# Attention, routed experts and MLP on one core: slab loads moved from GpSimd to SyncE, key copies, splits and logits reordered

**Profile.** One profiled execution on the slowest core, in us unless ns is written; L12 is line 12 of the kernel. 1 busy time (PEld: TensorE's weight loads), 2 busy tenths in 40 slices (PEclk: granted clock), 3 DMA queues, 4 the chain that ended last, 5 costly groups with the idle time before them and its releaser, 6 DMA issues.

```text
span 688.0 us, 11277 instructions
## 1 busy us (share of the span) xinstructions
PE 649.3 (94%) x3380; PEld 542.1 (79%) x3380; DVE 473.4 (69%) x944; ACT 405.9 (59%) x762; POOL 164.1 (24%) x206
## 2 busy tenths in 40 slices
PE   5996997989699999999999999999999999999997
PEld 4686887987588787888888888888888888888885
DVE  6874655556666975144114468999989899898886
ACT  6674755653546775154235267776666666666664
POOL 3669869516110003221012202000020000110000
PEclk9998999889899999999999999999999999999999
DMA  8859788729856995357115501000110000010001
GB/s 294 245 117 238 174 206 202 204 70 339 300 216 241 349 361 180 47 170 265 58 62 174 193 18 61 1 16 16 31 61 2 3 14 1 15 48 0 1 1 61
DMA packets 56714, 86.93 MB, mean 126 GB/s; under 512 B 32632, under 2 KB 32648, under 8 KB 55504
## 3 DMA queue, kind: packets, MB, share of 16 engines
q1 hardware_dynamic: 48608, 61.77, 29.6%
q0 software_dynamic: 7600, 24.41, 10.7%
q10 hardware_dynamic: 448, 0.02, 0.0%
HBM read 63.50 MB, written 13.74 MB: 112 GB/s over the span
## 4 chain that ended last, share of the span: by engine, by line
PE 76%; DMA 9%; DVE 4%; ACT 3%; POOL 3%; SPq 2%; issue 2%; DVEq 0%; ACTq 0%; POOLq 0%
PE bank L1781 20%; PE bank L1796 18%; PE bank L1744 11%; PE bank L1723 11%; PE bank L1496 7%; DMA raw_late<-in_moe_w_dram 4%; PE bank L1570 2%; DVE weights L1243 2%; ACT weights L883 2%; PE bank L1596 2%; SPq L422 1%; DMA raw_early<-in_moe_w_dram 1%; DMA kraw<-in_k_dram 1%; PE bank L1619 1%; PE bank L1598 1%
## 5 line engine op out<-in xcount | busy, mean ns | idle before, releaser
L1781 PE MATMUL bank<-X2T,weights 128*128 128x512 f32 x576 | 143.1, 397 | 0.0
L1796 PE MATMUL bank<-weights,G 128*128 128x512 f32 x576 | 139.3, 391 | 1.8 <-DVE G L1243 1.8
L1796 PEld LDWEIGHTS bank<-weights,G 128*128 128x128 f32 x576 | 108.0, 188 | 26.4 <-DVE G L1243 2.6
L1781 PEld LDWEIGHTS bank<-X2T,weights 128*128 128x128 f32 x576 | 107.7, 188 | 24.9
L1723 PE MATMUL bank<-weights,XT 128*128 (+1 forms) x432 | 110.6, 406 | 4.8 <-DVE XT L1243 4.8
L1744 PE MATMUL bank<-weights,HT 128*128 (+1 forms) x456 | 111.2, 398 | 1.8 <-DVE HT L1243 1.8
L1744 PEld LDWEIGHTS bank<-weights,HT 128*128 128x128 f32 x456 | 84.2, 188 | 21.6 <-issue 2.5
L1723 PEld LDWEIGHTS bank<-weights,XT 128*128 128x128 f32 x432 | 81.2, 192 | 24.7 <-issue 5.3
L935 ACT ACTIVATE qd<-bank,coef 128x512 f32<-128x512 f32 x48 | 33.1, 689 | 75.6 <-PE bank L1781 75.5
L1243 DVE TENSOR_TENSOR HT<-bank,HT 128x512 fp32r<-128x512 f32 x38 | 24.6, 686 | 72.2 <-ACT HT L963 68.8
L835 ACT ACTIVATE es<-es,nmx 128x182 f32<-128x182 f32 x96 | 42.7, 445 | 41.1 <-DVE nmx L1127 41.0
(11 more groups left out here) (240 smaller groups left out, 1112.5 us busy)
## 6 DMA issues: line engine op xcount, KB each, us to landing
raw_early<-in_moe_w_dram SPq DMA_DIRECT2D x14, 1024.0 KB, 6.3
raw_late<-in_moe_w_dram SPq DMA_DIRECT2D x14, 1024.0 KB, 9.3
KWs<-KW SPq DMA_DIRECT2D x48, 182.0 KB, 3.9
y_in_order<-yo POOLq DMA_DIRECT2D x19, 256.0 KB, 3.8
xg<-x_by_slot POOLq DMA_DIRECT2D x18, 256.0 KB, 5.6
x_all<-in_moe_w_dram POOLq DMA_DIRECT2D x8, 512.0 KB, 5.5
qraw<-in_q_dram SPq DMA_DIRECT2D x12, 256.0 KB, 5.5
VA<-in_v_dram SPq DMA_DIRECT2D x20, 104.0 KB
```

The source lines that it names most:

```text
L1781: last = T_.matmul(bank[6 + f % 2][:, :], W[:, 0, wa, kc * F2 + f * P:kc * F2 + (f + 1) * P], X2T[c % 2][:, xa, kc * C_TOK:(kc + 1) * C_TO ...
L1796: last = T_.matmul(bank[tt][:, :], G[:, f % 2, ga, tt * P:(tt + 1) * P], W[:, 1, wa, f * DM:(f + 1) * DM], start=(f == 0 and n_ == 0), sto ...
```

**Starting point.**

- time, median of 3 runs: 684.55 us (682.8 to 686.22)
- profiled execution, its own time: 689.5 us
- span of its profile: 688.0 us
- PE busy: 649.3 us (94%)
- DVE busy: 473.4 us (69%)
- ACT busy: 405.9 us (59%)
- POOL busy: 164.1 us (24%)
- chain of waits, share of PE / DMA / DVE / ACT / POOL: 76% / 9% / 4% / 3% / 3%
- idle time of PE ahead of the scores, ended by KWs: 9.5 us in 3 waits, longest 5.7
- idle time of PE ahead of the first expert products, ended by XT: 4.8 us in 2 waits, longest 4.2

**Task.**

```python
k_sum = k.reshape(B, H, nb, block, D).max(axis=3)        # block 32
v_sum = v.reshape(B, H, nb, block, D).mean(axis=3)
scores_l = scale * np.matmul(q, k.transpose(0, 1, 3, 2))  # masked to |i - j| < 16
scores_s = scale * np.einsum('bhsd,bhnd->bhsn', q, k_sum) + np.log(block)
a = softmax(np.concatenate([scores_l_m, scores_s], axis=-1))
x = np.matmul(a, v_all)                                   # 1536 rows x 512
...
logits = xn @ en.T / tau                                  # x and expert_emb normed
expert_idx = np.argmax(logits, axis=1)
for e in range(E):                                        # w1[e] 512x1024, w2[e] 1024x512
    out[mask] = gate_w[mask, None] * (np.maximum(x[mask] @ w1[e], 0.0) @ w2[e])
...
h = x @ w_in                                              # 512 x 2048
g = P(h) / (Q(h) + 1e-06)
return g @ w_out
```

**Change tried.** The eight loads of the slab are issued by SyncE in its loop over the tiles. POOL copies the first half of tile 3's keys ahead of the third value sums, splits one part of the slab per tile in tiles 3 to 10, and scatters tiles 0 to 5 in two groups of three. The rank and the slot of tile 9 (the tenth) come two units sooner; the logits of tile 10 (the eleventh) come on DVE behind the scaling of the last rows. On TensorE three warming products stand ahead of the last transposes, and a second group of three is gone. The second expert's chunk 1 is split ahead of the first tile's relu, and its chunks 2 and 3 ahead of those of the third expert.

```diff
@@ -451,6 +451,21 @@
                 sp.dma_start(KWs[0:D, r, h0:h0 + 4, :].bitcast(F32), KW[D:P, r, h0:h0 + 4, :].bitcast(F32)).then_inc(kws_in[r][half], 16)
                 sp.dma_start(KWs[D:P, r, h0:h0 + 4, :].bitcast(F32), KW[0:D, r, h0:h0 + 4, :].bitcast(F32)).then_inc(kws_in[r][half], 16)
 
+            def load_raw(j):
+                c, half = divmod(j, 2)
+                if j >= 2:
+                    sp.wait_ge(w0_ready, j - 1)
+                else:
+                    sp.wait_ge(ks_mm, 1)
+                if c < 2:
+                    dst = raw0[half].rearrange("p (k f) -> p k f", f=F)
+                    src = w1_v[0, :, c * HALFK + half:c * HALFK + half + 1, :]
+                else:
+                    at = (c - 2) * HALFF + half * HALFF // 2
+                    dst = raw0[half].rearrange("p (k f) -> p k f", f=DM)
+                    src = w2_v[0, :, at:at + HALFF // 2, :]
+                sp.dma_start(dst, src).then_inc(raw0_in[half], 16)
+
             load_k(0)
             load_k(1)
             load_k(2)
@@ -479,6 +494,11 @@
                 if T + 2 < NT:
                     load_q(T + 2)
                 load_v(T)
+                if T == 2:
+                    load_raw(0)
+                    load_raw(1)
+                if 2 <= T - 1 < 2 * CHUNKS:
+                    load_raw(T - 1)
                 if T == 4:
                     store_means(2)
                 if T % TB < 2 and T >= TB:
@@ -487,10 +507,8 @@
             sp.wait_ge(scattered, 16 * (NT - 2))
             sp.dma_start(xg[0], xs[0:P, :]).then_inc(x0_in, 16)
             sp.wait_ge(pv_mm, UNITS)
-            def load_half(e, half, first=False):
+            def load_half(e, half):
                 for c in range(half * PER, (half + 1) * PER):
-                    if first and c == 1:
-                        sp.wait_ge(x0_in, 16)
                     sp.wait_ge(half_ready[half], (e - 1) * PER + c % PER + 1)
                     sp.dma_start(raw_tile(c, F if c < 2 else DM), expert_chunk(e, c)).then_inc(raw_in[c], 16)
 
@@ -499,7 +517,7 @@
                     sp.wait_ge(half_ready[half], (E - 1) * PER + c % PER + 1)
                     sp.dma_start(raw[c], win_v[:, c, :]).then_inc(raw_in[c], 16)
 
-            load_half(1, 0, True)
+            load_half(1, 0)
             sp.wait_ge(bx_mm, 1)
             sp.wait_ge(scattered, 16 * NT)
             sp.wait_ge(ss_done, NT)
@@ -538,23 +556,6 @@
 
             link(G_.memset(ident[:, :], 0.0))
             keep_where(ident[:, :], ALU.not_equal, 0, [[-1, P]], 1, 1.0).then_inc(ident_ready, 1)
-
-            def load_raw(j):
-                c, half = divmod(j, 2)
-                if j >= 2:
-                    pool.wait_ge(w0_ready, j - 1)
-                elif j == 1:
-                    pool.wait_ge(en_ready, 1)
-                else:
-                    pool.wait_ge(ks_mm, KG)
-                if c < 2:
-                    dst = raw0[half].rearrange("p (k f) -> p k f", f=F)
-                    src = w1_v[0, :, c * HALFK + half:c * HALFK + half + 1, :]
-                else:
-                    at = (c - 2) * HALFF + half * HALFF // 2
-                    dst = raw0[half].rearrange("p (k f) -> p k f", f=DM)
-                    src = w2_v[0, :, at:at + HALFF // 2, :]
-                pool.dma_start(dst, src).then_inc(raw0_in[half], 16)
 
             loc = mask[:, :, NSUM:KEYS]
             out_of = MASKED / SCALE
@@ -617,8 +618,6 @@
                 pool.wait_ge(hi0_done, j + 1)
                 G_.tensor_tensor(dst[:, LO, :], raw0[j % 2], dst[:, HI, :].bitcast(F32), ALU.subtract)\
                   .then_inc(w0_ready, 1)
-                if j + 2 < 2 * CHUNKS:
-                    load_raw(j + 2)
 
             split_q(0)
             windows(0, 0)
@@ -648,12 +647,10 @@
                          allow_small_or_imprecise_dtypes=True))
             link(G_.memset(tri[:, :, :], 1.0))
             keep_where(tri[:, :, :], ALU.is_ge, 0, [[1, E], [-1, E]], 0, 0.0).then_inc(consts_ready, 1)
+            windows(3, 0)
             mean_v(2)
-            load_raw(0)
-            load_raw(1)
-
-            SPLITS = {3: (0,), 4: (1,), 5: (2,), 6: (3,), 7: (4,), 8: (5, 6), 9: (7,)}
-            SCATTERS = {6: (0,), 7: (1,), 10: (2, 3), 11: (4, 5)}
+
+            SCATTERS = {10: (0, 1, 2), 11: (3, 4, 5)}
             def scatter(T):
                 pool.wait_ge(slot_ready, T + 1)
                 pool.wait_ge(x_done, T + 1)
@@ -669,14 +666,15 @@
                                       in_=VA[:, 0, :], in_offset=None).then_inc(done, 16)
 
             for T in range(3, NT):
-                windows(T, 0)
+                if T > 3:
+                    windows(T, 0)
                 windows(T, 1)
                 if T + 1 < NT:
                     split_q(T + 1)
+                if T - 3 < 2 * CHUNKS:
+                    split_slab0(T - 3)
                 for t in SCATTERS.get(T, ()):
                     scatter(t)
-                for j in SPLITS.get(T, ()):
-                    split_slab0(j)
             G_.iota(iota_row[:, :], pattern=[[1, P]], base=0, channel_multiplier=0,
                     allow_small_or_imprecise_dtypes=True).then_inc(row_ready, 1)
             for T in range(NT - 6, NT - 1):
@@ -995,21 +993,22 @@
                 for half in range(2):
                     act.wait_ge(ht_mm, half + 2)
                     A_.copy(HT[:, HI, half * BANK:(half + 1) * BANK], bank[2 + half][:, :]).then_inc(ht_hi, 1)
-                split_hi(0, 1, 1)
+                split_hi(0, 1, 2)
                 x_hi(1)
+                split_hi(0, 1, 3)
                 new1, e1, other1 = after
                 with act.If(new1):
                     split_hi(e1, other1, 0)
-                    split_hi(e1, other1, 1)
                 relu(1)
                 x_hi(2)
-                split_hi(0, 1, 2)
-                split_hi(0, 1, 3)
+                with act.If(new1):
+                    split_hi(e1, other1, 1)
                 act.wait_ge(g2_mm, 2)
                 A_.copy(yo[:, :], bank[5][:, :]).then_inc(y_sb, 1)
 
             x_hi(0)
             split_hi(0, 1, 0)
+            split_hi(0, 1, 1)
             relu(0, (0,))
             act.wait_ge(tab_ready, 1)
             here = tile_at(1)
@@ -1213,9 +1212,7 @@
                     make_x(u // 4 - 1)
                 if u == UNITS - 1:
                     chosen(NT - 3, bank[0])
-                if u == UNITS + 2:
-                    dve.wait_ge(lg_mm, NT - 1)
-                    place(NT - 3)
+                if u == LOOPS - 1:
                     make_logits(NT - 2)
                     best(NT - 2, bank[1])
                     chosen(NT - 2, bank[0])
@@ -1227,6 +1224,8 @@
                     make_logits(T)
                 if u % 2 == 0 and 2 <= u < UNITS + 2:
                     copy_pt(u - 2)
+                if u == UNITS:
+                    place(NT - 3)
                 if u in (1, 2):
                     wide_max(2, (u - 1) * ROW // 4, ROW // 4, ROW // 2)
                 if u == 3:
@@ -1456,19 +1455,20 @@
                     dve.wait_ge(ht_hi, half + 1)
                     cols = slice(half * BANK, (half + 1) * BANK)
                     lo_of(HT[:, LO, cols], bank[2 + half][:, :], HT[:, HI, cols]).then_inc(ht_lo, 1)
-                split_lo(0, 1, 1)
+                split_lo(0, 1, 2)
                 x_lo(1)
+                split_lo(0, 1, 3)
                 counts()
                 rows_in_order()
                 new1, e1, other1 = after
                 with dve.If(new1):
                     split_lo(e1, other1, 0)
+                x_lo(2)
+                with dve.If(new1):
                     split_lo(e1, other1, 1)
-                x_lo(2)
-                split_lo(0, 1, 2)
-                split_lo(0, 1, 3)
 
             split_lo(0, 1, 0)
+            split_lo(0, 1, 1)
             dve.wait_ge(tab_ready, 1)
             here = tile_at(1)
             first_tile(here)
@@ -1664,6 +1664,8 @@
                         wait_qs(pe, min(2 * T + 5, STACKS - 1))
                         ranks(T - 1)
                     logits(T)
+                if u == UNITS:
+                    ranks(NT - 3)
                 if u < UNITS:
                     scores(u)
                 if u % 4 == 3 and (u + 3) // 2 < STACKS:
@@ -1677,12 +1679,12 @@
                 if u % 4 == 0 and u >= 8:
                     x_columns((u - 8) // 4)
                 if u == UNITS + 1:
-                    ranks(NT - 3)
+                    pe.wait_ge(slot_ready, NT - 2)
                     logits(NT - 2)
                 if u == LOOPS - 1:
                     pe.wait_ge(w0_ready, 2 * CHUNKS)
+                    keep_warm(bank[3], 3)
                     x_columns(NT - 1)
-                    keep_warm(bank[3], 3)
                     ranks(NT - 2)
 
             def first_rows(T):
```

**After the run.** Run time stayed within half a per cent, down by 0.41%.

| | before | changed |
|---|---|---|
| median, 22 runs each | 687.0 us | 684.56 us |
| ratio to before | | 0.9959 (95%: 0.9940 to 0.9978) |
| profiled execution, its own time | 689.5 us | 682.29 us |
| span, mean granted clock | 688.0 us, 0.98 | 680.8 us, 0.987 |
| idle time of TensorE (span less busy) | 38.7 us | 34.6 us |

The ratio gives a gain of 0.41% of 687.0 us, that is 2.8 us (the two medians are 2.4 us apart); 10.5 us were forecast. The longer series puts the kernel before at 687.0 us, not at the 684.55 us of its first three runs. So the profiles differ by 7.2 us, more than the kernels do.

The account below looks back on a forecast made before the run. TensorE, busy for 383 of the last 388 us, sets the end, so only the first 190 us can shorten. Terms 4.5 + 2 + 0.5 + 1.5 + 2.5 + 1 - 1.5 = 10.5 us give 674 us, from 667 to 684.

Parts of the forecast that it names:

- Wait at 53 to 60 us: Tile 3's scores wait for swapped key copies; copying the first half ahead of the value sums gains 4.5 us.
- Idle time of 84 to 118 us: TensorE idle in attention: one split per tile without POOL's loads gains 2 us at 114-118, 0.5 us at 84-100.
- The cost of slab loads ahead of the swaps: In attention, slab loads of 512 KB ahead of the swaps in one queue may cost 1.5 us.
- the strong counter-case: Slab loads waiting for POOL's splits delay eight swaps 2 us each: 16 us against 12 gained, about 689 us; slower 0.09.
- The end of attention: Behind attention, one keep-warm group of about 1.5 us goes, the other fills idle 1.43 us: about 1.5 us gained.
- The wait for XT: Behind attention TensorE waits 4.19 us behind a DVE split; moving that split behind XT removes 2.5 us.
- The clock: Less idle time on TensorE keeps the granted clock up (0.69 in 53-60 us, 0.89 in 114-118): 1 us gained.

Follow-up runs that it names:

- attention part alone: Kernel before plus SyncE slab loads, tile 3's first key copies ahead of value sums, one split per tile, scatters in two threes; ratio 1.0025, median 689.99 us.
- expert part alone: Kernel before plus only the new order of the second expert's splits and its chunk 1 loaded without waiting for stored rows; ratio 0.9984, median 687.99 us.

**Why the prediction was wrong in its size.**

The forecast was 10.5 us (674 us, counted from the 684.55 us of three runs); the change gained 2.8 us by the ratio of 22 runs each (medians 684.56 and 687.0 us). Two profiles of the changed kernel are drawn on: the first of a span of 695.9 us at a mean clock of 0.966, the second of 680.8 us at 0.987. The kernel before has one, of 688.0 us at 0.980. "Tile 8" and so on are the marks at which TensorE transposes that tile's finished attention rows; a lead is how much sooner a kernel reaches a mark than the kernel before.

The main cause: the change does free TensorE's time in attention, 8.6 us up to tile 8 in the second profile, and then loses 6.7 us of it between tiles 8 and 10, because it also gathers six scatters at tiles 10 and 11, right ahead of two more. The prediction had no term for the scatters. From the transposes of tile 8 to those of tile 10:

| kernel | tile 8 to 9 | tile 9 to 10 | lead at tile 8 | lead at tile 10 |
|---|---|---|---|---|
| before | 8.2 us | 7.4 us | | |
| changed, scatters 3 + 3 at tiles 10, 11 (first profile) | 12.6 us | 13.5 us | 10.9 us | 0.5 us |
| the same (second profile) | 12.7 us | 9.6 us | 8.6 us | 1.9 us |
| attention part alone, 3 + 3 | 12.4 us | 11.6 us | 8.9 us | 0.5 us |
| changed, all six at tile 11, behind the last key copies | 13.4 us | 8.2 us | 5.0 us | -1.0 us |
| expert part alone, scatters as before | 9.8 us | 7.2 us | 2.8 us | 1.4 us |
| changed, scatters as before (1, 1, 2, 2) | 10.2 us | 8.6 us | 9.5 us | 6.3 us |
| changed, one scatter per tile | 8.7 us | 8.2 us | 3.9 us | 2.6 us |

Each row is one profiled execution. In the four with six scatters gathered at tiles 10 and 11 or at 11 alone, 12.4 to 13.4 us pass between tiles 8 and 9; in the four without, 8.2 to 10.2 us. Only the place of the scatters differs between the changed kernel and the last two. Put back as before, they leave 6.3 us of lead at tile 10 instead of 0.5 to 1.9. With one scatter per tile the ratio to the kernel before 0.9959 (0.9940 to 0.9978) became 0.9863 (0.9825 to 0.9901).

The small lead of that kernel at tile 8 isn't the scatters' doing alone: its profile has a wait of 3.32 us for key copies at 65 us, before the first scatter. The kernel with all six at tile 11 has the same wait, although it does the same as the changed kernel until some 119 us: its lead at tile 7 is 3.5 us, where the two profiles of the changed kernel have 9.4 and 7.0. So a single lead varies by some 6 us with one and the same code; the steps from tile 8 to tile 10 are the finding. Nor is the gain in time as well measured as the hole: another series of four runs of the unedited changed kernel had 0.9886 (0.9827 to 0.9945).

That the scatters stand ahead of the last key copies is not the reason: with all six behind them the hole stayed at 13.4 us. And that attention runs ahead is not it either: with the scatters put back the lead at tile 8 was 9.5 us, and the step to tile 9 10.2 us.

The loss is idle time and the lower clock that followed it. From tile 8 to tile 10 TensorE was idle for 0.4 us before and for 4.7 us in the second profile, and its busy time rose from 15.2 to 17.6 us (granted clock 0.98 and then 0.85, 1.00 before). In the first profile the same stretch had 3.6 us idle and 22.4 us busy, with the clock at 0.50 from tile 9 to 10; in the attention part alone 3.7 and 20.3 us, with 0.56 there.

How the scatters do it is not settled. What came late is shown: TensorE's signals for finished work. In the second profile DVE stood still for 3.6 us until signals came whose products TensorE's timeline has 3 to 4 us earlier, with DMA busy for 0.97 of 126 to 130 us. The longest stretch of 117 to 140 us without a signal of TensorE, though three or more of its groups had ended by its timeline, was 4.3 us there, 3.4 us in the first profile, 5.0 us with the attention part alone, 3.0 us with all six at tile 11, 2.9 us with the scatters put back, 1.5 us with one per tile, and there was none of over 1 us in the kernel before. The expert part alone had one of 3.2 us with the scatters as before, so the count of scatters is not all of it. The scatters go out through POOL's queue, and keys, values and queries through SyncE's. The Trainium skill ("DMA: Bandwidth & Descriptors", section "Issuing engines are not separate DMA queues") says that transfers started by different engines run on the same 16 DMA engines and interleave there. The DMA share near 1 with both queues filled agrees, but no run shows that this, and not some other thing that the burst blocks, is the way.

Point by point, as the prediction put it:

- Wait at 53 to 60 us, 4.5 us to be gained by copying the first half of tile 3's keys ahead of the value sums: the mechanism held, the size varies. The wait of 5.75 us is gone, and a new one of 2.48 us stands ahead of later scores at 63 us; at tile 2's transposes the lead is 3.9 us. In the two profiles whose wait at 65 us was 3.32 us, with the same code up to there, it is 1.9 and 1.7 us.
- Idle time of 84 to 118 us, 2.5 us from one split per tile and loads by SyncE: too low. The lead rose by 4.7 us more from tile 2 to tile 8 in the second profile (3.9 to 8.6), of which 3.7 us are idle time (6.9 us before, 3.2 changed); by 6.8 in the first (4.1 to 10.9), and by 3.1 with all six scatters at tile 11. (The prediction counted three slab splits between the key copies of 101.9 and 113.1 us in the kernel before; two stand there.)
- The cost of slab loads ahead of the swaps, 1.5 us, and the strong counter-case, each of eight swaps 2 us late: neither came. TensorE's waits for swapped key copies (KWs) were 5.6 us in 3 waits against 9.5 us in 3 before; without the one at 53 to 63 us, 3.1 us in 2 against 3.8 us in 2.
- The end of attention, 1.5 us from the keep-warm groups: about 1 us. Tiles 10 to 11 took 4.1 us instead of 4.7. From there to the first expert product 8.5 us passed with the whole change and 8.6 us with the attention part alone, which kept both groups, against 10.6 us before; but at clocks of 0.80, 1.00 and 0.68. At 1.00 the whole change (with the scatters put back) took 8.1 us, 0.5 us less than the attention part alone. So the removed group is worth some 0.5 us and the clock the greater part. Against it, TensorE waits for DVE's part of the tenth tile's rank, which the change brings forward: 0.9 us in three of the five profiles with the whole change, 0.2 and 0.3 us in the others, nothing in those without it. The prediction has no term for this.
- The wait for XT, 2.5 us to be gained: the wait fell from 4.19 to 1.60 us with that part alone. TensorE is then idle for 2.0 us more in the next 112 us (3.3 against 1.3 us, mostly waits for split weights and hidden values), but that profile's lead of 3.2 us stays to the end (3.4 us), as its clock is higher. Over ten runs the part alone measured 0.9984 (0.9952 to 1.0016): no gain that can be told from none. Why the runs don't show the shorter wait stays open.
- The clock, 1 us: the sign isn't even fixed. TensorE's busy time, for nearly the same instructions, was 649.3 us before (clock 0.980), 646.2 us in the second profile of the changed kernel (0.987) and 659.0 us in the first (0.966). The two profiles of one and the same kernel differ by 15.1 us, 12.8 of them busy time and 2.3 idle time.

The failed step is the sum's missing term: the moved scatters, put at nothing, with which 6.7 us of lead were lost between tiles 8 and 10 in the second profile and 10.4 us in the first, against 3.2 us with the scatters put back and 1.3 us with one per tile. Stage by stage the second profile gives 8.6 - 6.7 + 0.6 us up to tile 11, 2.1 up to the first expert product (mostly clock) and 2.7 up to the products behind the wait for XT, in all 7.2 us at the end; the first is 7.9 us longer than the kernel before, with 9.7 us more of busy time and 1.8 us less of idle time. The gain of 2.8 us lies between the two. How much of the difference between 2.8 and 10.5 us each term has in the median run can't be read from single profiles. The medians with the scatters put back and with one per tile, 681.0 and 679.2 us, are 3.6 and 5.4 us under the 684.6 us of the changed kernel's long series, but only 1.4 and 3.2 us under the 682.4 us of its short one. So the bunched scatters are shown as the cause of the hole, and as a part of the missing gain whose size is open.

**What to carry to other kernels.**

A change that brings an engine forward also moves what was tucked behind it: list every group of transfers that the diff moves, those with no comment too, and look at what the DMA share is where they land. Lay the two kernels beside each other by marks in the work, tile by tile, and not by totals: a lead that grows to 9 us and falls to 2 is two findings, and a total shows neither. Try bulk scatters spread over the tiles in which they become ready, instead of in one burst where the next stage starts; here that kernel had the lowest median of all, 679.2 us. And take more than one profile before a lead of a few microseconds is read: the same code gave 3.5 to 9.4 us at one and the same mark.

**What the runs showed of the hardware.**

TensorE's clock fell behind the hole, and for how long differed. In the first profile the 3.1 us of idle time ending at 130.55 us were followed by the lower level almost up to 160 us, though TensorE was busy for most of that time. Windows of the first profile of the changed kernel (span 695.9 us):

```profile
118.00:140.00 22.00, 18.63 (x129) 18.15 (x128) 10.53 (x56) 11.36 (x41) 9.08 (x12) 0.75 0.49 153
140.00:150.00 10.00, 9.77 (x48) 9.47 (x48) 3.23 (x16) 3.27 (x10) 2.38 (x3) 0.50 0.21 67
```

The second profile had 0.92 and 1.00 in these two windows, behind a wait of 2.9 us. The attention part alone (an execution of 689.88 us) had a wait of 2.95 us and then a clock of 0.56 from 133.8 to 145.4 us, with TensorE busy all that time. 0.50 is 1.2 of 2.4 GHz. The Trainium skill ("TensorE: Matmul & The Clock Gate", section "What's actually happening") holds that the lower rate is the resting state and that activity lifts it. The windows agree that idle time comes ahead of the fall; why the clock stayed down so long in two of these executions and not in the third, no run shows.

TensorE's signals can come later than its timeline suggests. In the changed kernel (second profile) nine signals came from 131.89 to 132.30 us for groups whose products the timeline has between 127.1 and 130.5 us, while DVE and ACT stood still. A wait whose release the view calls "remote" can be such a signal of an engine that looks long done.
